# Linear attention before two dense layers: a pair's preparation and scores moved by one step, and a prologue in halves and thirds

**Profiler page.** How to read it: one execution, slowest core, us unless ns; L and a number is a source line. 1 busy time by engine, 2 the same in 40 slices (tenths; PEclk the granted TensorE clock), 3 DMA queues, 4 the chain that set the end, 5 groups by cost and what they waited for, 6 DMA issues and landing times.

```text
span 904.7 us, 14267 instructions
## 1 busy us (share of the span) xinstructions
PE 891.3 (99%) x5754; PEld 756.3 (84%) x5754; DVE 442.2 (49%) x614; ACT 299.5 (33%) x561; POOL 303.6 (34%) x267
## 2 busy tenths in 40 slices
PE   8899999999999999999999999999999999999998
PEld 8799988888888888888888888888888888888886
DVE  7987775555646555561245633333333333333332
ACT  4453333223233222322344532332232332332222
POOL 4333332323322232222334343243343343252332
PEclk9999999999999999999999999999999999999999
DMA  9532123021130203012023100100100100100101
GB/s 285 183 80 58 38 66 80 2 78 49 32 80 0 80 1 80 3 47 70 1 71 105 36 1 1 36 1 0 36 1 1 35 1 1 36 1 0 36 1 35
DMA packets 31984, 39.44 MB, mean 44 GB/s; under 512 B 2096, under 2 KB 25136, under 8 KB 31920
## 3 DMA queue, kind: packets, MB, share of 16 engines
q1 hardware_dynamic: 31920, 38.55, 14.9%
HBM read 33.82 MB, written 4.72 MB: 43 GB/s over the span
## 4 chain that ended last, share of the span: by engine, by line
PE 90%; issue 5%; POOL 3%; DMA 1%; ACT 0%; DVE 0%; POOLq 0%; SPq 0%; ACTq 0%
PE y_ps L796 14%; PE y_ps L797 14%; PE y_ps L798 14%; PE h_ps L796 10%; PE h_ps L798 9%; PE h_ps L797 9%; PE a_ps L797 3%; PE a_ps L796 3%; PE a_ps L798 3%; POOL g_lo L379 2%; PE a_ps L741 2%; PE t_ps L797 1%; PE t_ps L796 1%; PE t_ps L798 1%; PE a_ps L733 1%
## 5 line engine op out<-in xcount | busy, mean ns | idle before, releaser
L379 POOL TENSOR_TENSOR g_lo<-g,g_hi 128x512 fp32r<-128x512 f32 (+1 forms) x208 | 255.4, 1228 | 581.9 <-ACT g_hi L466 581.9
L796 PE MATMUL y_ps<-g_lo,w_hi 128*128 128x512 f32 (+1 forms) x624 | 233.0, 373 | 1.0 <-POOL g_lo L379 0.9
L797 PE MATMUL y_ps<-g_hi,w_hi 128*128 128x512 f32 (+1 forms) x624 | 232.5, 373 | 0.0
L798 PE MATMUL y_ps<-g_hi,w_lo 128*128 128x512 f32 (+1 forms) x624 | 232.5, 373 | 0.0
L459 ACT ACTIVATE g<-h_ps 128x512 f32<-128x512 f32 (+1 forms) x151 | 83.5, 553 | 360.7 <-PE h_ps L798 355.7
L614 DVE SCALAR_TENSOR_TENSOR g<-g 128x512 f32<-128x512 f32 x96 | 66.5, 692 | 227.6 <-ACT g L459 227.6
L796 PE MATMUL h_ps<-x_lo,w_hi 128*128 128x512 f32 (+1 forms) x453 | 170.5, 376 | 1.9 <-ACT w_hi L420 1.6
L798 PE MATMUL h_ps<-x_hi,w_lo 128*128 128x512 f32 (+1 forms) x453 | 166.5, 368 | 0.0
L797 PE MATMUL h_ps<-x_hi,w_hi 128*128 128x512 f32 (+1 forms) x453 | 166.4, 367 | 0.0
L796 PEld LDWEIGHTS y_ps<-g_lo,w_hi 128*128 128x128 f32 x624 | 117.5, 188 | 22.3 <-issue 1.3
L797 PEld LDWEIGHTS y_ps<-g_hi,w_hi 128*128 128x128 f32 x624 | 117.5, 188 | 20.7
(11 more groups left out here) (101 smaller groups left out, 814.6 us busy)
## 6 DMA issues: line engine op xcount, KB each, us to landing
qk_sb<-qk SPq DMA_DIRECT2D x24, 448.0 KB, 6.0
y_all<-w SPq DMA_DIRECT2D x16, 384.0 KB, 11.2
alpha_sb<-decays SPq DMA_DIRECT2D x24, 224.0 KB, 4.8
v_sb<-v SPq DMA_DIRECT2D x24, 192.0 KB, 4.1
y<-y_all SPq DMA_DIRECT2D x18, 256.0 KB, 2.8
qk_sb<-w SPq DMA_DIRECT2D x8, 384.0 KB, 3.0
alpha_sb<-w SPq DMA_DIRECT2D x4, 384.0 KB, 3.2
att<-w SPq DMA_DIRECT2D x4, 384.0 KB, 2.9
```

Of the source, the lines that this page charges most:

```text
L379: nc.gpsimd.tensor_tensor(g_lo[:, s % G_RING, 0:w_], g32[:, s % G32_RING, 0:w_], g_hi[:, s % G_RING, 0:w_].bitcast(F32), ALU.subtract).the ...
L796: nc.tensor.matmul(out_, wh, lo, start=start, stop=False)
L797: nc.tensor.matmul(out_, wh, hi, start=False, stop=False)
L798: last = nc.tensor.matmul(out_, wl, hi, start=False, stop=stop)
```

**Timings so far.**

| | before |
|---|---|
| median of three runs | 906.55 us |
| profiled execution, its own time | 906.43 us |
| its span in the profile | 904.7 us |
| TensorE busy | 891.3 us (99%) |
| VectorE busy | 442.2 us (49%) |
| ScalarE busy | 299.5 us (33%) |
| GpSimd busy | 303.6 us (34%) |
| TensorE busy from 90 to 900 us | 808.62 of 810.00 us |
| TensorE busy from 36 to 50 us | 11.16 of 14.00 us, granted clock 0.88 |

**Reference program.**

```python
def _attn_ref(q, k, v, alpha):            # batch 4, 8 heads, 768 positions, head size 48
    for t in range(S):
        state = alpha[:, :, t, :, None] * state + np.einsum('bhd,bhe->bhde', k[:, :, t], v[:, :, t])
        y[:, :, t] = np.einsum('bhd,bhde->bhe', q[:, :, t], state)

def _moe_ref(x, w_in, w_out, alpha):      # 3072 tokens, 384 -> 2048 -> 384
    h = x @ w_in
    g = np.maximum(h, 0.0) + alpha * np.minimum(h, 0.0)
    return g @ w_out

def _moe2_ref(x, w_in, w_out):            # the same sizes
    h = x @ w_in
    g = np.where(h >= 1, h, np.where(h <= -1, 0.0, (h + 1) ** 2 / 4))
    return g @ w_out

x = attention output, as 3072 x 384
return _moe2_ref(_moe_ref(x, ...), ...)
```

**Modification.** The lags of `PLAN` are changed: the second unit of every pair from p = 2 on gets its product, inverse and scaling one step sooner (10, 9, 8 in place of 9, 8, 7), and the scores of the first pair come one step later (5 in place of 6). In the prologue the decays of unit 0 are loaded in two halves on two queues and scanned in two halves; the order of the stages, of the weight splits on ScalarE and VectorE, and the places and numbers of the idle matmuls are changed; the bank for the state sums of unit 0 is another one; the turned outputs of unit 1 lie in three banks and are converted in thirds, each with its own semaphore count, for which the first product of step 0 waits one by one; unit 1's sums now come after its turn, followed by an idle product; the slopes are made earlier, and the low part of weight tile 4 is made after the first two activations.

```diff
@@ -43,19 +43,22 @@
 
 PLAN = {}
 SCORED_AT = {}
-PIECES = ((("prod", 13), ("inv", 12), ("scale", 11)), (("prod", 9), ("inv", 8), ("scale", 7)))
+PIECES = ((("prod", 13), ("inv", 12), ("scale", 11)), (("prod", 10), ("inv", 9), ("scale", 8)))
 FIRST_PIECES = ((("prod", 12), ("inv", 11), ("scale", 10)), (("prod", 9), ("inv", 8), ("scale", 7)))
+LAGS = (("scores", 6), ("keys", 4), ("mix", 2), ("turn", 0))
+FIRST_LAGS = (("scores", 5), ("keys", 4), ("mix", 2), ("turn", 0))
 for _p in range(1, UNITS // 2):
     _turn = 12 + 8 * (_p - 1)
-    SCORED_AT[_turn - 6] = _p
+    _lags, _pieces = (FIRST_LAGS, FIRST_PIECES) if _p == 1 else (LAGS, PIECES)
+    SCORED_AT[_turn - _lags[0][1]] = _p
     for _i in range(2):
-        for _stage, _lag in (("scores", 6), ("keys", 4), ("mix", 2), ("turn", 0)) + (FIRST_PIECES if _p == 1 else PIECES)[_i]:
+        for _stage, _lag in _lags + _pieces[_i]:
             PLAN.setdefault(_turn - _lag, []).append((_stage, 2 * _p + _i))
 ORDER = ("turn", "scores", "keys", "prod", "inv", "scale", "mix")
-FIRST_PLAN = [("keys", 0), ("scores", 0), ("keys", 1), ("scores", 1), ("outputs", 0), ("sums", 0), ("outputs", 1),
-              ("turn", 0), ("sums", 1), ("turn", 1)]
+FIRST_PLAN = [("keys", 0), ("scores", 0), ("sums", 0), ("keys", 1), ("scores", 1), ("outputs", 0), ("outputs", 1),
+              ("turn", 0), ("turn", 1), ("sums", 1)]
 WARM = 24
-FILL = {("scores", 0): 5, ("turn", 1): 4}
+FILL = {("sums", 0): 4, ("sums", 1): 1}
 
 
 def plan_of(step):
@@ -127,6 +130,10 @@
         a_ps = [ctx.enter_context(nc.psum_tensor(f"a_ps{i}", [P, 512], F32)) for i in range(2)]
         t_ps = ctx.enter_context(nc.psum_tensor("t_ps", [P, 512], F32))
 
+        first_half_loaded = sem("first_half_loaded")
+        first_half_done = sem("first_half_done")
+        x_first_hi = sem("x_first_hi")
+        x_first_lo = sem("x_first_lo")
         alpha_loaded = [sem(f"alpha_loaded{i}") for i in range(2)]
         qk_loaded = [sem(f"qk_loaded{i}") for i in range(QK_RING)]
         v_loaded = [sem(f"v_loaded{i}") for i in range(2)]
@@ -238,7 +245,7 @@
 
         def sums_of_pair(u):
             half = PAIRS * HD
-            bank, at = ((a_ps, y_ps)[u][1], 0) if u < 2 else (t_ps, half * (u % 2))
+            bank, at = ((h_ps, y_ps)[u][1], 0) if u < 2 else (t_ps, half * (u % 2))
             return bank[:, at:at + half].rearrange("p (h d) -> p h d", h=PAIRS)
 
         def scored(u, e):
@@ -262,6 +269,10 @@
 
         def turn_bank(u):
             return (t_ps, y_ps[2])[u] if u < 2 else a_ps[u % 2]
+
+        def turn_of_second(m):
+
+            return ((y_ps[2], a_ps[0], a_ps[1])[m])[:, 0:P]
 
         def att_of(u):
             return att[:, u % 2]
@@ -304,7 +315,8 @@
                     wait_split_out(sp, i - RAW_SECOND)
                 sp.dma_start(raw_of(i), w[1, i - FT]).then_inc(raw2_loaded[(i - FT) % RAW_SECOND], 16)
 
-            load_alpha(0)
+            half = PAIRS // 2
+            sp.dma_start(by_pair(alpha_sb[0:ROWS, 0, 0:SCAN])[:, 0:half, 1:SEG], decays[0][:, 0:half]).then_inc(first_half_loaded, 16)
             load_qk(0)
             load_alpha(1)
             load_qk(1)
@@ -367,6 +379,7 @@
                                         w_hi[:, i, D_MODEL:].bitcast(F32), ALU.subtract).then_inc(w_lo_out_early, 1)
 
             def keep_last(u):
+                pool.wait_ge(first_half_done, 1)
                 pool.wait_ge(prod_done, u + 1)
 
                 ge(pool, state_done, 2 * states_before(u - KEPT_RING + 1) if u >= KEPT_RING else 0)
@@ -439,6 +452,11 @@
                 act.wait_ge(o_turned, u + 1)
 
                 ge(act, h_done, FT * (n - 1))
+                if u == 1:
+                    for m in range(KT):
+                        nc.scalar.activation(x_hi[:, 0, m, CHUNK:2 * CHUNK], turn_of_second(m),
+                                             ACT.Copy).then_inc(x_hi_done if m == KT - 1 else x_first_hi, 1)
+                    return
                 nc.scalar.activation(x_hi[:, n % 2, :, j * CHUNK:(j + 1) * CHUNK],
                                      turn_bank(u)[:, 0:D_MODEL].rearrange("p (m t) -> p m t", m=KT),
                                      ACT.Copy).then_inc(x_hi_done, 1)
@@ -480,26 +498,27 @@
                 nc.scalar.activation(y_of(n, m), y_ps[m][:, 0:width(n)].rearrange("p (c t) -> p c t", t=CHUNK),
                                      ACT.Copy).then_inc(y_copied[m], 1)
 
+            half = PAIRS // 2
+            act.dma_start(by_pair(alpha_sb[0:ROWS, 0, 0:SCAN])[:, half:, 1:SEG], decays[0][:, half:]).then_inc(alpha_loaded[0], 16)
             copy_k(0)
             split_w(0)
             split_w(1)
+            copy_k(1)
             split_w(2)
+            split_w(3)
             copy_outputs(0)
-            copy_k(1)
             copy_outputs(1)
             turn_hi(0)
             turn_hi(1)
-            split_w(3)
             split_w(4)
-            for s in range(AHEAD):
-                relu_of(s)
+            relu_of(0)
+            hidden_hi(0)
+            relu_of(1)
             split_w(5)
 
             for n in range(BLOCKS):
                 for f in range(FT):
                     s = FT * n + f
-                    if s == 0:
-                        hidden_hi(0)
                     if f == 0 and n >= 1:
                         copy_y(n - 1, 0)
                         copy_y(n - 1, 2)
@@ -534,15 +553,22 @@
 
             def running_product(u):
                 al = alpha_sb[0:ROWS, u % 2]
+                begin = 0
+                if u == 0:
+                    begin = SCAN // 2
+                    dve.wait_ge(first_half_loaded, 16)
+                    nc.vector.tensor_tensor_scan(prod[0:ROWS, 0:begin], al[:, 0:begin], starts[0:ROWS, 0:begin], 0.0,
+                                                 ALU.mult, ALU.add).then_inc(first_half_done, 1)
                 dve.wait_ge(alpha_loaded[u % 2], 16 * load_count(u))
 
                 ge(dve, q_scaled, u)
                 ge(dve, last_kept, u)
-                nc.vector.tensor_tensor_scan(prod[0:ROWS], al[:, 0:SCAN], starts[0:ROWS], 0.0,
+                nc.vector.tensor_tensor_scan(prod[0:ROWS, begin:], al[:, begin:SCAN], starts[0:ROWS, begin:], 0.0,
                                              ALU.mult, ALU.add).then_inc(prod_done, 1)
 
             def inverse(u):
                 al = alpha_sb[0:ROWS, u % 2]
+                dve.wait_ge(first_half_done, 1)
                 dve.wait_ge(prod_done, u + 1)
                 ge(dve, inv_done, u)
                 ge(dve, k_scaled, u)
@@ -596,6 +623,16 @@
             def turn_lo(u):
                 n = block_of(u)
                 j = u - STARTS[n]
+                if u == 1:
+                    for m in range(KT):
+                        if m < KT - 1:
+                            dve.wait_ge(x_first_hi, m + 1)
+                        else:
+                            dve.wait_ge(x_hi_done, 2)
+                        nc.vector.tensor_tensor(x_lo[:, 0, m, CHUNK:2 * CHUNK], turn_of_second(m),
+                                                x_hi[:, 0, m, CHUNK:2 * CHUNK].bitcast(F32),
+                                                ALU.subtract).then_inc(x_lo_done if m == KT - 1 else x_first_lo, 1)
+                    return
                 dve.wait_ge(x_hi_done, u + 1)
                 cols = slice(j * CHUNK, (j + 1) * CHUNK)
                 nc.vector.tensor_tensor(x_lo[:, n % 2, :, cols], turn_bank(u)[:, 0:D_MODEL].rearrange("p (m t) -> p m t", m=KT),
@@ -649,16 +686,16 @@
             for u in range(2):
                 for e in range(2):
                     mask(u, e)
+            dve.wait_ge(slopes_loaded, 16)
+            nc.vector.tensor_scalar(slopes[:], slopes[:], -1.0, 1.0, ALU.mult, ALU.add).then_inc(slopes_set, 1)
             update_state(0)
             turn_lo(0)
             turn_lo(1)
             update_state(1)
-            dve.wait_ge(slopes_loaded, 16)
-            nc.vector.tensor_scalar(slopes[:], slopes[:], -1.0, 1.0, ALU.mult, ALU.add).then_inc(slopes_set, 1)
             dve.wait_ge(slopes_set, 1)
-            split_w(EARLY)
             for s in range(AHEAD):
                 activate(s)
+            split_w(EARLY)
 
             for n in range(BLOCKS):
                 for f in range(FT):
@@ -746,6 +783,7 @@
                 if not keeps_state(u):
                     return
                 vs, sums = v_of(u), sums_of_pair(u)
+                pe.wait_ge(v_loaded[u % 2], 16 * load_count(u))
                 pe.wait_ge(k_tok_done, states_before(u) + 1)
                 for h in range(PAIRS):
                     for e in range(2):
@@ -759,7 +797,8 @@
                     pe.wait_ge(k_tok_done, states_before(u) + 1)
                 o = o_tok[:, u % 2]
                 for m in range(KT):
-                    last = nc.tensor.transpose(turn_bank(u)[:, m * P:(m + 1) * P], o[:, m * P:(m + 1) * P], ident[:])
+                    to = turn_of_second(m) if u == 1 else turn_bank(u)[:, m * P:(m + 1) * P]
```

(19 more changed lines are left out.)

**Forecast.** TensorE was taken to bound the kernel, idle 1.4 of 810 us from 90 us on. Terms 2.4 + 2.0 + 1.7 + 1.3 = 7.4 us, of which 5.7 were kept for small new waits: 900.8 us, range 898.5 to 903.9.

**After the run.** Change in run time: +1.9%.

The changed kernel took 923.89 us (median of four runs, 921.98 to 924.63) where the kernel before, in the same comparison, took 906.67 us. The ratio is 1.0187 (95% interval 1.0175 to 1.0200). I had predicted 900.8 us, in a range of 898.5 to 903.9 us. The profiled execution took 921.98 us.

A forecast was written before the change was run, and what follows sets the result against it.

The forecast's parts named there:

- the first term of my sum: TensorE's two later waits for a scaled q, before later pairs' scores, both go with the second unit scaled sooner: -2.4 us.
- The first pair's later scores: TensorE's longest wait, 2.7 us before the first pair's scores, shrinks as TensorE does a step's products meanwhile: -2.0 us.
- the slow stretch behind the idle one: Behind the first pair's idle stretch the clock falls to 0.87, 0.50, 0.78; the 1.7 us cost should go with it.
- the wait for the late masks: With the first pair's scores later, VectorE's masks come late and hold the next product for about 0.7 us.
- The prologue: First product some 1.1 us sooner, second products 3 us; worth only what VectorE's queue moves, 1.3 us at most.
- VectorE's full queue: Up to 40 us VectorE is nearly always busy, the first pair's q last in its queue; limits the prologue's worth.
- The moved weight split: Prologue: the third product, at 22.89 us, waits on an activation behind a 1.72 us weight split, which now comes after it.
- the slower outcome that I had described: Clock at half for some 6 us, VectorE's masks and scans collide in one step: 908.5 us; slower by over 0.2%: 0.04.

**Why the prediction was wrong.**

The change is slower because the sooner scans (VectorE's running products of the decays, one step earlier for the second unit of a pair) need decays that are not loaded yet, and because VectorE's 3 us of state update and then the activation for TensorE queue behind that wait. With only the second unit's product, inverse and scaling put back to their old steps, the rest of the change took 901.48 us, ratio 0.9947 to the kernel before; with all of it kept and only the loads of SyncE's queue reordered, 899.32 us, ratio 0.9919. As made, it took 923.89 us. VectorE's waits for decays before its full scans were 80.7 us there, 6.4 us before.

**The step that failed** was the first term of my sum: the two later waits of TensorE for a scaled q, 2.4 us together, would go because the second unit is scaled a step sooner. I moved VectorE's work in thought and took its inputs as given. The decays of unit 5 were asked for at 53.21 us, behind a v load that waits for the mix (outputs and state sums) of the pair before, and in the old plan the scan came one step after that mix. In the new plan it came in the same step, ahead of the mix's state update. The sum had no term for this wait. The old plan had left just enough room: with it, VectorE never waits over 1.3 us for such a scan, where it now waits up to 9.4. The listing of the loads and the wait of the v load were in the code I had read; the distance between a load's release and its user had to be measured, and it was not.

The two waits did go, and they are worth something once the decays come in time: in the kernel before with reordered loads, the sooner scans gained 1.7 us (904.49 against 906.16 us; 1.5 us by the ratios); in the changed kernel they gained 2.5 us (ratio 0.9919 with sooner scans and reordered loads, 0.9947 with neither, in two comparisons whose intervals just meet). The 2.4 us were not all the term's own, though: with the rest of the change made and the second unit at its old steps, only one such wait was left, 1.3 us.

**The mechanism, step by step.** In the stall around 56 us VectorE stood 5.13 us before the scan. Scan, state update, activation took until 61.25 us; TensorE, two steps ahead, had used up its 4 us of ready products and stood for 3.12 us. VectorE's wait repeats for all ten pairs, and for eight of them TensorE has an idle stretch that the profile lists: 3.1 to 3.4 us for pairs 2 to 4, 0.6 to 0.7 us for five later ones. In the blocks 256 tokens wide (pairs 2 to 4) it costs about 5 us a pair, in those 512 wide, where two steps are about twice as long, about 1 us a pair: with the sooner scans only in the wide blocks the span was 906.4 us against 899.0 without any. Putting the state update ahead of the scan, with the decays as late as ever, took away most of the loss (903.68 us), since the 3 us were then done inside the wait; with that order and the decays in time it took 903.39 us, which is the same. So the loss takes both, late data and ready work behind it.

**Where the 21.2 us between the profiles with and without the sooner scans are (920.2 and 899.0 us).** TensorE is idle 17.1 us between 17 and 430 us in the one and 3.9 us in the other: 13.2 us. The granted clock of 0.89 from 80 to 110 us and of 0.91 from 110 to 130 us, where the other has 1.00, is 3.3 + 1.8 = 5.1 us at most, as some of the low clock falls into idle time. The last 2.9 us or a little more lie in starts that are late under the drawn tail of the matmul before, of which single stalls show 0.1 to 0.26 us each. I have summed that last part only by subtraction.

**The first pair's later scores** I had put at 2.0 us, and 1.7 us for the slow stretch behind the idle one, 3.7 together. Alone they gave 3.1 us (903.26 us). The estimate of 0.7 us for the wait for the late masks was 0.82 us. The sum held, but not its split. Of 56 executions of the kernel before in three comparisons, the three with a granted clock of 1.000 (none of them was profiled) took 903.56, 903.57 and 904.43 us; 45 had 0.994 to 0.996 and a median of 907.08 us. With the later scores, six of nine executions had 1.000, at 902.58 to 903.98 us. So at full clock the two kernels are within about 1 us of each other, and most of the 3.1 us is clock. The profile of before, with a clock of 0.998, was one of six of the milder kind (905.75 to 906.41 us), so its 1.7 us was less than a usual execution loses.

**The prologue** I had put at 1.3 us at most. Alone it took 903.59 us, a gain of 3.0 us. The start of the first product moved by 1.8 us, not 1.1, and q of the first pair by 2.4 us. That VectorE's full queue holds TensorE's lead back was right: TensorE starts the second product of step 0 3.7 us sooner (21.29 against 24.94 us), but q of the first pair comes only 2.4 us sooner. But "at most" 1.3 us was too small a bound for what the queue itself moves. The moved weight split, on which the prediction had counted, is not needed for the gain: alone, in the kernel before, it moved the third product by 1.2 us and yielded 1.0 us, and but the new prologue without it took 902.29 us, no longer than with it (903.59 us). Which other part of the prologue moves the queue stays open.

**The sum** of the terms was 7.4 us at full credit. With the loads in time the kernel is 7.3 us faster than before (0.0081 of 906.6 us). That these agree so closely is partly luck: the prologue gave 1.7 us more than its term and the later scores 0.6 us less, and together the two gave 4.8 us (901.48 us), not the 6.1 us of their single gains. The gains had the right order of size, and one unread dependency turned them into a loss of 17 us. The chance of 0.04 that I gave to slower was far too small, and the slower outcome that I had described (half clock and colliding tasks of VectorE, 908.5 us) lacked the wait that ends last, the one for the decays.

The Trainium skill says in "DMA: Bandwidth & Descriptors", in the section on the anatomy of one DMA, that "DMA engines do not wait on semaphores": a wait is held by the issuing sequencer, before dispatch. That section describes transfers issued by GpSimd; the loads here are SyncE's, and the runs agree for them: the load of unit 5's decays, whose buffer was free at 35.18 us, was issued at 53.21 us because the load ahead of it in the program waited, and with the order of the loads changed the same load went at 35.75 us.

**What to carry to other kernels.**

Before a task is moved sooner, follow each of its inputs back to the instruction that lets its load go, and read the wait of every load ahead of it in the same queue; a load with no wait of its own is as late as the latest one before it. On an engine that runs in program order, put what is ready ahead of what may have to wait, or see to it that nothing waits: the late loads cost about 24 us with 3 us of ready work behind each wait (ratio 1.0187 against 0.9919 with the loads in time) and nothing that can be told with that work ahead (903.68 against 903.39 us). A wait costs only what outlasts the lead of the bounding engine, so a shift that costs 1 us in wide steps can cost 5 us in narrow ones.

**What the runs showed of the hardware that I had not expected.**

The same idle stretch does not always bring the same clock. In seven kernels of this case TensorE was idle for 2.67 us before the first pair's scores. In one (the new prologue with the weight split put back) no window of 2 us after it is below 1.00. In the kernel before the windows were 0.87, 0.50, 0.78; in the new prologue alone and with the weight split moved alone about the same; in the kernel before with reordered loads, after the same 2.67 us, 0.92, then 0.50 three times, then 0.88. By the rows that is from nothing to at most 3.4 us lost: (1-0.92) + 3 x (1-0.50) + (1-0.88) = 1.7 windows of 2 us. By the windows the seven profiles show three sizes of loss: none once, about 1.7 us three times, about 3.4 us three times. It is not a property of the kernel: one and the same kernel, the one before, had a granted clock of 1.000 in three of its 56 executions (903.56 to 904.43 us), 0.998 in six (905.75 to 906.41 us) and 0.994 to 0.996 in 45 (median 907.08 us). So a single profile can show a clock loss that is not the usual one, and two single profiles should be compared only with their clocks beside them. What decides between the three is not settled. The Trainium skill, in "TensorE: Matmul & The Clock Gate", section on what is actually happening, calls the number of slow matmuls at a kernel's start "run-variable"; that such a spread also follows an idle stretch in mid-kernel is what these windows show.

Busy time hides small stalls of TensorE. A matmul of 512 columns is drawn 0.39 to 0.40 us long and the next can start after 0.23 us, so a late start of up to 0.17 us counts as busy. The Trainium skill's "Perfetto Trace Analysis", section on the tensor engine's instructions, says that the end of a matmul in the trace is an estimate; the rows agree, and starts have to be compared with starts.
